# An attention and mixture kernel: two thirds of each product are issued ahead of the probability tile's turning

## The chip, the cores and the metric

One Trainium2 chip, of which the kernel uses one core. The metric is the time of one execution on the device in microseconds, and the median of several runs stands for a kernel. The profile is of one further execution.

## What is computed

Attention over 2 x 8 heads of 768 rows with 64 columns, in which a row sees only the rows of its own bucket; then two mixtures of experts over the 1536 x 512 result, one over all of its four experts and one over the best two of eight.

```python
q_bits = (np.einsum('bhsd,dk->bhsk', q, proj) > 0)
...
mask = q_bucket[:, :, :, None] == k_bucket[:, :, None, :]
scores = np.where(mask, scale * np.matmul(q, k.transpose(0, 1, 3, 2)), -1e9)
attn = np.exp(scores - np.max(scores, axis=-1, keepdims=True))
attn = attn / (np.sum(attn, axis=-1, keepdims=True) + 1e-09)
x = np.matmul(attn, v)
...
out += p[:, e:e + 1] * (np.maximum(x @ w1[e], 0.0) @ w2[e])      # first mixture, 4 experts
...
out[mask] += top2_w[mask, k, None] * (np.maximum(x[mask] @ w1[e], 0.0) @ w2[e])   # second, 8 experts
```

## The kernel before

Attention comes first, then the first mixture, then the second. Every value that goes into a matmul is split into a rounded upper part and the rest, so most products are made twice or three times.

**Tiles.** The 768 rows of a head are six tiles of 128 queries. One tile is one step; the steps are counted by n over all 96, by s = 0 to 11 within a pair of heads, and by i = 0 to 5 within a head (i is s modulo 6). The loop runs over eight pairs of heads, the first and the last written out and the six between them a hardware loop; the twelve steps of a pair are written out in each engine's program. The order of the work is that order by hand. Engines meet by semaphores.

**One tile's way.** TensorE makes the scores of a tile in `qk` (line 457, into psS, two buffers). VectorE takes the negative row maximum (`row_max`, line 650, negmax) and from it the scale and bias of the exponential (escale, ebias). ScalarE makes the exponential (`exp`, line 553, probs, two buffers). TensorE turns the 128 x 768 tile by six transposes in two banks of three (`turn`, line 469, psT), and adds to pt_ready behind each bank. ScalarE copies each bank, rounded, to pth (`high`, line 545), VectorE subtracts this from the bank and writes the rest to ptl (`low`, line 661). Only then may the next tile's turning write the bank (pt_lo).

**The product.** Three tiles are a half, m. When all three are turned, `pv` multiplies them with the values: six chunks with an upper and a lower part each, into psO, in three thirds of four matmuls (line 491), one third in each of the next three steps. The first third waits for the last `low` of the half, for the split values, and for the product before to be taken out of psO (o_summed). The second and third wait for nothing. The third adds to o_ready: then ScalarE takes the lower 64 rows (`take_low`, line 567, olow) and VectorE adds the upper ones (`combine`, line 677), GpSimd scales.

**Small jobs in psM.** One bank, psM, serves everything else, one job after the other, each waiting until the one before has been emptied (misc_freed). `misc_index` gives each step up to two places for them, slot 0 and slot 1: the preparation of later heads (`prep`, transposes of q and k in lines 440, taken by ScalarE in line 539, and their bits in line 444, taken by VectorE in line 642) and, at i = 1 and i = 4, the norm of a half (`norm`, line 478): the reciprocal of the row sums (`inverse` on VectorE, rinv, line 672) is turned, and ScalarE takes it (`take_norm`, line 561, rnorm). At i = 1 and i = 4 slot 0 holds the norm and slot 1 a preparation; else a step has slot 0 alone. The last two heads have no head after next to prepare.

**Order within a step before the change.** TensorE: scores of tile n + 2, turning of tile n, slot 0, one third of the product, slot 1. ScalarE: exponential of tile n + 1, `high` of tile n twice, slot 0, and in every third step `take_low`, then slot 1. VectorE: row maximum of tile n + 2, bits of slot 0, `low` of tile n twice, `inverse` in each step with s % 3 == 0, `combine` in each with s % 3 == 2, bits of slot 1. Third 0 of a product falls on i = 0 and 3, third 1 on i = 1 and 4, third 2 on i = 2 and 5.

The first mixture's first matmuls (line 1110) begin when the last pair's output has been split, which is after all of attention.

Of the kernel before, what the change touches and what calls it, by code (L numbers as in the profile page):

```python
# [125 lines left out]
def attention(nc, q, k, v, proj, xh, xl, ident, one, acc, unit, m):  # L126
# [4 lines left out]
    with ctx:  # L131
# [74 lines left out]
        def pairs(engine, body):  # L206

            body(0)
            with engine.Fori(1, PAIRS - 1) as pr:
                body(pr)  # L210
            body(PAIRS - 1)

        def is_last(pr):
            return isinstance(pr, int) and pr == PAIRS - 1

        def misc_at(pr, s, slot):

            if isinstance(pr, int):
                return MISC.get((pr * STEPS + s, slot))
            at = MISC.get((STEPS + s, slot))  # L220
            if at is None:
                return None
            index, what = at
            return (pr * MISC_PER_PAIR + (index - MISC_PER_PAIR),
                    what[:1] + ((pr * 2 + (what[1] - 2)) if what[0] == "prep" else
                                (pr * 4 + (what[1] - 4)),) + what[2:])
# [15 lines left out]
        def parity(what, s):  # L242
            return (s // QT + 1 + (s % QT >= 2)) % 2
# [180 lines left out]
        @block.tensor  # L424
        def _(pe):
            def wait_misc(index):
                pe.wait_ge(misc_freed, index)

            def prep(head, j, g, index, bank=psM):

                if bank is psM:
                    wait_misc(index)
                elif g >= 4:
                    wait_misc(4)
                if g < 4:
                    if g == 0:
                        pe.wait_ge(qk_split, head * 2 + 2)
                    for t in range(HT):
                        src = cat[j][:, g // 2, (g % 2) * HT + t, :]
                        mm = pe.transpose(bank[:, t * P:(t + 1) * P], src, ident[:])  # L440
                else:
                    cols = slice((g - 4) * HALF, (g - 3) * HALF)
                    for part in range(4):
                        mm = pe.matmul(bank[:, 0:HALF], pj[:, part, :], (qT, kN)[part // 2][j][:, cols],
                                       start=part == 0, stop=part == 3)
                mm.then_inc(misc_filled, 1)

            def qk(n, j, i, landed):

                if i == 0:  # L450
                    pe.wait_ge(copied[j], landed)
                if not isinstance(n, int) or n >= 2:
                    pe.wait_ge(probs_ready, n - 1)
                out, rows = psS[i % 2], slice(i * P, (i + 1) * P)
                for part, (a, b) in enumerate(((qT, k2), (qmask, kmask))):
                    for h in range(2):
                        mm = pe.matmul(out[:, h, 0:HALF], a[j][:, rows], b[j][:, h * HALF:(h + 1) * HALF],  # L457
                                       start=part == 0, stop=part == 1)
                mm.then_inc(scores_ready, 1)

            def turn(n, i):

                pe.wait_ge(probs_ready, n + 1)
                for b in range(2):
                    if not isinstance(n, int) or n >= 1:
                        pe.wait_ge(pt_lo, n * 2 + (b - 1))
                    for c in range(HT):
                        chunk = b * HT + c
                        mm = pe.transpose(psT[b][:, c * P:(c + 1) * P],  # L469
                                          probs[i % 2][:, chunk * P:(chunk + 1) * P], ident[:])  # L470
                    mm.then_inc(pt_ready, 1)

            def norm(m, par, index):

                wait_misc(index)
                pe.wait_ge(rinv_ready, m + 1)
                for t in range(HT):
                    mm = pe.transpose(psM[:, t * P:(t + 1) * P], rinv[:, par, t:t + 1].to_broadcast([P, P]),
                                      ident[:])
                mm.then_inc(misc_filled, 1)  # L480

            def pv(m, par, j, third, v_need):

                if third == 0:
                    pe.wait_ge(pt_lo, m * 6 + 6)
                    pe.wait_ge(v_split, v_need)
                    if not isinstance(m, int) or m >= 1:
                        pe.wait_ge(o_summed, m)
                for c in range(third * 2, third * 2 + 2):
                    for part, src in enumerate((pth, ptl)):  # L490
                        mm = pe.matmul(psO[:, 0:HALF], vcat[j][:, c, :], src[:, par, c, :],
                                       start=c == 0 and part == 0, stop=c == QT - 1 and part == 1)
                if third == 2:
                    mm.then_inc(o_ready, 1)

            pe.wait_ge(ident_ready, 2)
            for g in range(4):
                prep(0, 0, g, g, first_banks[g])
            pe.wait_ge(const_ready, N_CONST)
            for g in range(4, 6):  # L500
                prep(0, 0, g, g, first_banks[g % 4])
            for g in range(4):
                prep(1, 1, g, 6 + g)
            for t in range(2):
                qk(t, 0, t, COPIES * 16)

            def body(pr):
                last = is_last(pr)
                for s in range(STEPS):
                    n, i = pr * STEPS + s, s % QT  # L510
                    if not (last and s >= STEPS - 2):
                        j2, i2 = (s + 2) // QT % 2, (s + 2) % QT
                        qk(n + 2, j2, i2, (pr + (s + 2) // STEPS + 1) * (COPIES * 16))
                    turn(n, i)
                    for slot in range(2):
                        if slot == 1 and not (isinstance(pr, int) and pr == 0 and s < 3):
                            ms = s // 3 - 1
                            pv(pr * 4 + ms, ms % 2, ms // 2 % 2, s % 3, pr * 4 + (2 * (ms // 2) + 2))
                        at = misc_at(pr, s, slot)
                        if at is None:  # L520
                            continue
                        index, what = at
                        if what[0] == "prep":
                            prep(what[1], parity(what, s), what[2], index)
                        else:
                            norm(what[1], (s - 4) // 3 % 2, index)

            pairs(pe, body)
            norm(4 * PAIRS - 1, 1, MISC[HEADS * QT + 1, 0][0])
            for third in range(3):  # L530
                pv(4 * PAIRS - 1, 1, 1, third, 2 * HEADS)
# [1222 lines left out]
```

## Time and profile before

| what | value |
|---|---|
| median of three runs | 1273.49 us (1266.98 to 1278.01) |
| profiled execution, its own time | 1272.5 us |
| span of the profile | 1270.9 us |
| instructions in the span | 19819 |
| TensorE busy, matmuls | 1179.5 us (93%) |
| TensorE busy, weight loads | 1038.1 us (82%) |
| VectorE busy | 546.3 us (43%) |
| ScalarE busy | 416.7 us (33%) |
| GpSimd busy | 602.6 us (47%) |
| attention's row maxima | 96, from 23.7 to 288.5 us |

The shares are means over three parts of quite different kind, so they say little of attention; the rows below are from there. PE is TensorE's matmuls, PEld its weight loads (a matmul's weights are loaded beside the one before it), DVE is VectorE, ACT ScalarE, POOL GpSimd. A row in order of time gives the start in us, the length in us, the engine, the line, and what is written from what; a mark in brackets is the engine's idle time just before, and who ended it. Rows of one operation that follow each other are merged into one with a count. A start of a group of weight loads is taken as the start of its matmuls' work.

### The profile page before, as it was taken

The page shows a single profiled execution, that of the slowest core. Times are in us where ns is not written, and L with a number is a line of the kernel's source. Part 1 is how long each engine was busy: PE and PEld are TensorE (multiplying, and loading weights), DVE is VectorE, ACT ScalarE, POOL GpSimd, SP SyncE. Part 2 cuts the span into 40 slices and gives each one's busy share as a digit, 9 for nine tenths or more (in the row PEclk, how much of TensorE's full clock was granted, in tenths as well). Part 3 has the DMA queues.
Part 4 walks back from the last instruction along what each step waited for, and adds up shares of the span by engine and source line. Part 5 has one row for each costly group of instructions (what it writes and reads, how often), then busy time and mean ns, then how long its engine had stood idle before and what let it go on. Part 6 is the DMA issues. An engine that isn't in the chain of part 4 may idle for free.

```text
span 1270.9 us, 19819 instructions
## 1 busy us (share of the span) xinstructions
PE 1179.5 (93%) x6254; PEld 1038.1 (82%) x6255; DVE 546.3 (43%) x1165; ACT 416.7 (33%) x853; POOL 602.6 (47%) x302
## 2 busy tenths in 40 slices
PE   4999999996999999999999999986599999999991
PEld 4898898886999999999999999865478888888871
DVE  6999999994222222222222432454821111111112
ACT  3888888883111111111111111221122223222222
POOL 4345555545622222222222504255846896996813
PEclk9999999998999999999999999997889999999996
DMA  4333333332954141411010101123424443543436
GB/s 120 93 81 86 85 85 79 77 96 104 333 192 166 34 166 34 165 37 33 21 45 0 67 34 34 55 87 125 146 78 140 139 141 112 171 146 112 138 97 207
DMA packets 49562, 132.14 MB, mean 104 GB/s; under 512 B 6768, under 2 KB 12912, under 8 KB 46192
## 3 DMA queue, kind: packets, MB, share of 16 engines
q1 hardware_dynamic: 33984, 81.26, 20.2%
q0 software_dynamic: 11504, 43.00, 10.2%
q10 hardware_dynamic: 4032, 7.34, 1.5%
q8 instruction: 25, 0.41, 0.1%
q14 instruction: 17, 0.14, 0.0%
HBM read 73.77 MB, written 44.04 MB: 93 GB/s over the span
## 4 chain that ended last, share of the span: by engine, by line
PE 66%; POOL 4%; issue 3%; DVE 2%; DMA 1%; ACT 0%; POOLq 0%; ACTq 0%; DVEq 0%
PE m_psH L1110 21%; PE m_psY L1128 19%; PE sl_psH L1272 11%; PE sl_psY L1308 11%; POOL sorted_x L1033 2%; PE sl_psT L1291 2%; PE sl_psX L1281 1%; DVE rt_share L1634 1%; POOL m_raw L1096 1%; DMA m_rest<-sorted_y,rt_level 0%; DVE rt_first L1626 0%; DVE rt_levelf L1622 0%; POOL m_w2l L1017 0%; DVE rt_order L1624 0%; POOL m_w2h L91 0%
## 5 line engine op out<-in xcount | busy, mean ns | idle before, releaser
L1336 ACT ACTIVATE m_hh<-m_psH 128x384 fp32r<-128x384 f32 x128 | 63.0, 492 | 443.7 <-PE m_psH L1110 443.7
L1458 DVE SCALAR_TENSOR_TENSOR m_hl<-m_psH,m_hh 128x384 fp32r<-128x384 f32 x128 | 71.4, 558 | 202.8 <-ACT m_hh L1336 202.8
L1469 DVE SCALAR_TENSOR_TENSOR acc<-m_psY,m_gates,acc 128x512 f32<-128x512 f32 x84 | 62.8, 750 | 144.6 <-PE m_psY L1128 144.4
L91 POOL TENSOR_TENSOR m_w1h<-m_w1raw,one 128x2048 fp32r<-128x2048 f32 x8 | 28.8, 3601 | 187.7 <-PE m_psH L1110 180.5
L1110 PE MATMUL m_psH<-xh,m_w1h 128*128 128x384 f32 x512 | 110.8, 337 | 4.4 <-PEq L131 4.4
L1110 PE MATMUL m_psH<-xl,m_w1h 128*128 128x384 f32 x512 | 110.3, 336 | 0.0
L1110 PE MATMUL m_psH<-xh,m_w1l 128*128 128x384 f32 x512 | 110.0, 336 | 0.0
L91 POOL TENSOR_TENSOR m_w1h<-m_raw,one 128x2048 fp32r<-128x2048 f32 x16 | 57.6, 3602 | 105.2 <-ACT sl_y L1415 51.3
L1128 PE MATMUL m_psY<-m_w2h,m_hh 128*128 128x512 f32 x384 | 103.7, 392 | 0.0
L1128 PE MATMUL m_psY<-m_w2l,m_hh 128*128 128x512 f32 x384 | 103.4, 391 | 0.0
L1128 PE MATMUL m_psY<-m_w2h,m_hl 128*128 128x512 f32 x384 | 103.0, 390 | 0.0
L1693 DVE TENSOR_TENSOR sl_hl<-sl_psT,sl_hh 128x512 fp32r<-128x512 f32 x56 | 36.1, 686 | 154.1 <-ACT sl_hh L1408 154.1
L370 POOL TENSOR_TENSOR acc<-olow,rnorm 64x384 f32 (+1 forms) x32 | 32.5, 1017 | 141.8 <-DVE olow L677 141.8
L661 DVE TENSOR_TENSOR ptl<-psT,pth 128x384 fp32r<-128x384 f32 x192 | 97.1, 547 | 2.6 <-ACT pth L545 2.6
L553 ACT ACTIVATE probs<-psS,ebias,escale 128x768 f32<-128x768 f32 x96 | 95.5, 995 | 6.4 <-DVE ebias L655 3.4
L1110 PEld LDWEIGHTS m_psH<-xh,m_w1h 128*128 128x128 f32 x512 | 90.9, 189 | 7.1 <-issue 4.7
L650 DVE TENSOR_REDUCE negmax<-psS 128x1 f32<-128x768 f32 x96 | 91.3, 952 | 12.4 <-PE psS L457 11.8
L545 ACT ACTIVATE pth<-psT 128x384 fp32r<-128x384 f32 x192 | 85.0, 494 | 22.8 <-PE psT L469 22.3
L1110 PEld LDWEIGHTS m_psH<-xl,m_w1h 128*128 128x128 f32 x512 | 91.9, 189 | 0.0
L1110 PEld LDWEIGHTS m_psH<-xh,m_w1l 128*128 128x128 f32 x512 | 91.2, 189 | 0.0
L469 PE MATMUL psT<-ident,probs 128*128 128x128 f32 x576 | 82.9, 278 | 5.2 <-DVE ptl L661 4.6
L1128 PEld LDWEIGHTS m_psY<-m_w2l,m_hh 128*128 128x128 f32 x384 | 72.0, 188 | 15.6
(237 smaller groups left out, 2382.0 us busy)
## 6 DMA issues: line engine op xcount, KB each, us to landing
m_raw<-in_moe_w POOLq DMA_DIRECT2D x27, 1024.0 KB, 5.7
sorted_x<-zero SPq DMA_DIRECT2D x6, 4096.0 KB, 16.2
m_w1raw<-in_moe_w SPq DMA_DIRECT2D x8, 1024.0 KB, 5.0
m_w2raw<-in_moe_w SPq DMA_DIRECT2D x8, 1024.0 KB, 6.4
sl_xrow<-sorted_x SPq DMA_DIRECT2D x29, 256.0 KB, 2.7
sorted_y<-sl_y ACTq DMA_DIRECT2D x28, 256.0 KB, 2.0
k<-kN SPq DMA_DIRECT2D x32, 192.0 KB
m_raw<-in_moe_w SPq DMA_DIRECT2D x5, 1024.0 KB, 5.0
```

Source lines behind the costliest of these rows:

```text
L91: return pool.tensor_tensor(dst, src, ones_like(one, src), ALU.mult)
L469: mm = pe.transpose(psT[b][:, c * P:(c + 1) * P], probs[i % 2][:, chunk * P:(chunk + 1) * P], ident[:])
L545: act.activation(pth[:, par, b * HT:(b + 1) * HT, (i % HT) * P:(i % HT + 1) * P], psT[b][:, 0:HALF].rearrange("p (c q) -> p c q", c=HT), A ...
L553: act.activation(probs[i % 2][:].rearrange("p (h c) -> p h c", h=2), psS[i % 2][:, :, 0:HALF], ACT.Exp, bias=ebias[:, i % 2:i % 2 + 1], sc ...
L650: dve.tensor_reduce(negmax[:, at], psS[i % 2][:, :, 0:HALF], AX.XY, ALU.max, negate=True).then_inc(max_ready, 1)
L661: dve.tensor_tensor(ptl[at], psT[b][:, 0:HALF].rearrange("p (c q) -> p c q", c=HT), f(pth[at]), ALU.subtract).then_inc(pt_lo, 1)
L1110: mm = pe.matmul(psH[fc % 2][:, 0:HALF], w[u][:, c, fc * P:(fc + 1) * P], x[:, b * KC + c, cols], start=n + c == 0, stop=n == 2 and c == K ...
L1128: mm = pe.matmul(psY[tile][:], h[g % 2][:, c, tile * P:(tile + 1) * P], w[u][:, c, :], start=n + c == 0, stop=n == 2 and c == FC - 1)
L1272: mm = pe.matmul(ps_h[:, half, :], a[:, c, :], weight_at(w, par, c * F + half * DM), start=k + c == 0, stop=k == 2 and c == KC - 1)
L1308: mm = pe.matmul(ps_y[:], a[:, c, :], weight_at(w, par, c // 4 * 4096 + c % 4 * DM), start=k + c == 0, stop=k == 2 and c == FK - 1)
L1336: act.activation(hh[g % 2][:, fc, :], psH[fc % 2][:, 0:HALF], ACT.Relu).then_inc(h_hi, 1)
L1458: dve.scalar_tensor_tensor(hl[g % 2][:, fc, :], psH[fc % 2][:, 0:HALF], 0.0, f(hh[g % 2][:, fc, :]), ALU.max, ALU.subtract).then_inc(h_lo, 1)
```

## The change

In a step with s % 3 of 1 or 2, the third of the product is now issued directly behind the scores, ahead of the turning. In a step with s % 3 of 0 (the first third) it stays where it was, behind the turning and slot 0. In the first pair the first three steps have no product, as before. Every instruction, its waits and its signals are the same; only TensorE's order is another.

```diff
--- before.py
+++ after.py
@@ -511,11 +511,17 @@
                     if not (last and s >= STEPS - 2):
                         j2, i2 = (s + 2) // QT % 2, (s + 2) % QT
                         qk(n + 2, j2, i2, (pr + (s + 2) // STEPS + 1) * (COPIES * 16))
+                    def product():
+                        ms = s // 3 - 1
+                        pv(pr * 4 + ms, ms % 2, ms // 2 % 2, s % 3, pr * 4 + (2 * (ms // 2) + 2))
+
+                    started = not (isinstance(pr, int) and pr == 0 and s < 3)
+                    if started and s % 3 > 0:
+                        product()
                     turn(n, i)
                     for slot in range(2):
-                        if slot == 1 and not (isinstance(pr, int) and pr == 0 and s < 3):
-                            ms = s // 3 - 1
-                            pv(pr * 4 + ms, ms % 2, ms // 2 % 2, s % 3, pr * 4 + (2 * (ms // 2) + 2))
+                        if slot == 1 and started and s % 3 == 0:
+                            product()
                         at = misc_at(pr, s, slot)
                         if at is None:
                             continue
```

## Rows read from the trace of the kernel before

**Rows 1.** Busy time by stretch: us from the start, then each engine's.

```profile
100.00:200.00 100.00, 98.52 (x649) 89.43 (x648) 94.37 (x224) 85.59 (x190) 51.09 (x42) 1.00 0.35 87
...
420.00:600.00 180.00, 180.00 (x914) 164.10 (x913) 48.75 (x76) 21.16 (x43) 49.25 (x12) 1.00 0.23 83
```

**Rows 2.** Waits, 20 to 310 us: total us, times, longest.

```profile
DVE negmax L650 <- PE psS L457: 11.8, 17, 5.7
...
PEld psT L469 <- DVE ptl L661: 8.2, 22, 0.7
...
DVE olow L677 <- ACT olow L567: 6.8, 15, 3.3
```

**Rows 3.** Order of time, the combine at i = 2 one head earlier: start, length.

```profile
153.90 0.55 DVE L677 TENSOR_TENSOR olow<-psO,olow 64x384 f32<-64x384 f32 x1
```

**Rows 4.** Order of time, step i = 2 of a head.

```profile
167.75 0.36 PEld L457 LDWEIGHTS psS<-k,qT 128*128 128x128 f32 x2
...
168.47 0.75 PEld L469 LDWEIGHTS psT<-ident,probs 128*128 128x128 f32 x6
...
169.18 0.87 ACT L545 ACTIVATE pth<-psT 128x384 fp32r<-128x384 f32 x2 [0.89 <-PE psT L469]
...
169.52 0.19 PEld L491 LDWEIGHTS psO<-pth,vcat 128*128 128x128 f32 x1
...
170.03 1.01 DVE L661 TENSOR_TENSOR ptl<-psT,pth 128x384 fp32r<-128x384 f32 x2
...
170.16 0.36 PEld L457 LDWEIGHTS psS<-k,qT 128*128 128x128 f32 x2
...
170.53 0.49 ACT L567 ACTIVATE olow<-psO 64x384 f32<-64x384 f32 x1
...
171.05 0.55 DVE L677 TENSOR_TENSOR olow<-psO,olow 64x384 f32<-64x384 f32 x1
```

**Rows 5.** Order of time, step i = 4 of the same head.

```profile
172.55 0.36 PEld L457 LDWEIGHTS psS<-k,qT 128*128 128x128 f32 x2
...
173.29 0.77 PEld L469 LDWEIGHTS psT<-ident,probs 128*128 128x128 f32 x6
...
174.11 0.90 ACT L545 ACTIVATE pth<-psT 128x384 fp32r<-128x384 f32 x2
...
174.26 0.30 PEld L478 LDWEIGHTS psM<-ident,rinv 128*128 128x128 f32 x3 [0.20 <-DVE rinv L672]
...
174.85 0.49 ACT L561 ACTIVATE rnorm<-psM 64x384 f32<-64x384 f32 x1
...
175.39 0.31 PEld L440 LDWEIGHTS psM<-ident,cat 128*128 128x128 f32 x3 [0.21 <-ACT rnorm L561]
```

**Rows 6.** Order of time, step i = 5 of the same head.

```profile
175.67 0.30 PEld L457 LDWEIGHTS psS<-k,qT 128*128 128x128 f32 x2
...
176.31 0.75 PEld L469 LDWEIGHTS psT<-ident,probs 128*128 128x128 f32 x6
...
176.69 0.96 DVE L650 TENSOR_REDUCE negmax<-psS 128x1 f32<-128x768 f32 x1 [0.29 <-PE psS L457]
...
177.34 0.87 ACT L545 ACTIVATE pth<-psT 128x384 fp32r<-128x384 f32 x2
...
179.13 0.55 DVE L677 TENSOR_TENSOR olow<-psO,olow 64x384 f32<-64x384 f32 x1 [0.25 <-ACT olow L567]
```

**Rows 7.** Order of time, from the product at i = 0 to the preparation at i = 1.

```profile
162.93 0.19 PEld L491 LDWEIGHTS psO<-pth,vcat 128*128 128x128 f32 x1
...
163.62 0.36 PEld L457 LDWEIGHTS psS<-k,qT 128*128 128x128 f32 x2
...
164.94 0.31 PEld L469 LDWEIGHTS psT<-ident,probs 128*128 128x128 f32 x3 [0.61 <-DVE ptl L661]
...
165.93 0.30 PEld L478 LDWEIGHTS psM<-ident,rinv 128*128 128x128 f32 x3 [0.22 <-issue]
...
167.12 0.30 PEld L444 LDWEIGHTS psM<-qT,pj 128*128 128x128 f32 x2 [0.27 <-ACT rnorm L561]
```

## The prediction

> **What bounds the kernel now.** I read the busy time by stretch first. In 100 to 200 us, the middle of attention, TensorE shows 98.52 us of 100 at a granted clock of 1.00 (the 2.4 GHz level), its weight loads 89.43, VectorE 94.37, ScalarE 85.59; in the mixtures after it TensorE is busy 180.00 of 180.00 us [rows 1]. The reader is to see two things: in attention three engines are nearly full, so the order of their work decides; behind attention TensorE alone decides, and starts when attention ends, so a microsecond lost in attention is lost at the end.
>
> Next the waits between engines. VectorE waits little: 11.8 us for scores, of which 5.7 are one wait at the start, and 6.8 us for ScalarE's lower half of the output, 3.3 of them one wait at the end [rows 2]. That leaves some 10 us in 96 steps. TensorE waits 8.2 us, 22 times, at the turning, for VectorE to have emptied the bank [rows 2]. So VectorE has the least room.
>
> Then I followed one head in time. A head is six steps, which I call i = 0 to 5, and a turn of the pattern, from the combine of i = 2 to the next head's, takes 171.05 - 153.90 = 17.15 us [rows 3, 4]. Who released whom in this turn: the combine at i = 5 ends, VectorE runs on without a gap through i = 0 and 1 to the reciprocal, this lets TensorE do the norm turning, ScalarE empties it, the preparation follows, then the scores, and so on. The ring goes through all three engines; a delay at any link of it comes back each head.
>
> **What the change does to a step.** No instruction is added or removed. At i = 1, 2, 4, 5 the four matmuls of a product third go from behind the turning (and behind the first of the small jobs in psM) to ahead of it. They start no DMA, and these thirds wait on no semaphore. Their cost is 170.16 - 169.52 = 0.64 us behind transposes [rows 4] and 163.62 - 162.93 = 0.69 behind matmuls [rows 7]; ahead of the turning they stand behind the scores' matmuls, so I take 0.69. What is delayed by that is the turning and the psM job behind it; on ScalarE the copy "high" is queued on the turning with the small copies, "take_low" and the next exponential behind it; on VectorE "low" and what follows it. The signal o_ready of the last third comes earlier, but its taker on ScalarE stands behind "high" in order. SP's copies for the next heads wait for psM jobs and go at most a microsecond or so later, with several steps until their first reader.
>
> **i = 2.** Turning begins 0.72 after the scores (167.75, 168.47), "high" 0.71 after the turning, with ScalarE idle for 0.89 before it and waiting for just this [rows 4]. From "high" the order is rigid: take_low 1.35 later (170.53), combine 0.52 after that (171.05). VectorE came to the combine at 170.03 + 1.01 = 171.04, so nothing hides a delay. The turning goes to 169.16, "high" to 169.87, "low" to some 170.3 (half of the 0.87 for both halves of "high" later) and the combine to 171.74. **+0.69 us** for VectorE. It would be 0 if "high" had been kept by ScalarE, but the row names TensorE.
>
> **i = 3.** Order unchanged, but its first third waits for the combine (o_summed), whose end is now 171.74 + 0.55 = 172.29, so the third runs from some 0.08 later to 173.01 (with the 0.64). The scores of i = 4 come at 173.01 instead of 172.55 [rows 5], 0.46 late: less than the lag of 0.69.
>
> **i = 4.** This is the step in which the product covered something. Before: turning 173.29, norm turning 174.26 when the reciprocal is there, product, preparation at 175.39, after a further 0.21 of waiting until ScalarE has emptied the norm from psM [rows 5]. After: scores 173.01, product 173.74, turning 174.43, "high" 0.71 later at 175.14 (before it was 174.11 - 173.29 = 0.82, as ScalarE came late), the norm's copy 0.74 behind (as 174.11 to 174.85) at 175.88, the preparation 0.54 behind that (174.85 to 175.39) at 176.42. That is 1.03 late. 0.69 are the lag from i = 2, so this step adds **+0.34**. Bounds: if ScalarE came no later than now, 0; if nothing were given back by the missing product, the whole 0.69.
>
> **i = 5.** Scores follow the preparation by 0.28 (175.39, 175.67) and take 0.64 to the turning (176.31) [rows 5, 6]. "High" could have gone at 176.31 + 0.71 = 177.02 and went at 177.34 with no wait in its row, as ScalarE was not through with its own work: 0.32 of the shift is covered. After: 176.42 + 0.28 + 0.64 + 0.69 + 0.71 = 178.74. The combine follows "high" by 1.79 (177.34, 179.13) at 180.53 instead of 179.13: 1.40 late, so this step adds 1.40 - 1.03 = **+0.37**. The shortest possible is 0, the longest 0.69.
>
> **i = 0 and 1.** At i = 0 nothing moves. At i = 1 the turning waited until 164.94, its loads idle for 0.61, and stood 1.32 behind the scores at 163.62 [rows 7]; 0.72 + 0.69 = 1.41 fits but for 0.09. The norm turning at 165.93 has 0.22 of idle time before it (no releaser is named here; at i = 4 it is the reciprocal), and the preparation at 167.12 waits for ScalarE, so the 0.09 goes nowhere. The change fills the one wait that it could fill, and nobody was waiting for TensorE there. **0.**
>
> **Sum.** 0.69 + 0.34 + 0.37 = 1.40 us a head. Heads 0 to 13 prepare the head after next; heads 14 and 15 have no such jobs, TensorE has room there, and I count nothing (up to 0.69 each is possible). Head 0 has no product in its first three steps, so there it is 0.71. 13 x 1.40 + 0.71 = 18.9 us. The profiled execution took 1272.5 (span 1270.9, 1.6 around it), so 1291.4; the median of the three runs is 1273.5, 1.0 above it, so **1292**. They spread by 11 us; about 1% is what such a measurement can tell from no change.
>
> **A rule against this sum.** The wait at the turning is a row: 8.2 us [rows 2]. The Trainium skill ("Perfetto Trace Analysis", Optimization Strategies) says the goal is in general to keep the matmul engine busy; putting ready matmuls in front of a wait does just that. By that rule, those 8.2 us come back. The same page ("Identifying Performance Opportunities") tells to look for the gaps of the most-contended engine. By that, VectorE's gaps decide, and they grow here. The trace bears out the second: the gaps at VectorE name TensorE and ScalarE.
>
> **The rivals.**
> *Faster.* TensorE sets the pace and the waits at the turning are what it loses. For it: its busy time of 98.52 is the highest. Price: 8.2 us back, 1273.5 - 8.2 = **1265**. It decides if TensorE's order without waits takes longer than VectorE's per head. Against it: its waits are in each head, VectorE's are short, and i = 1, where the wait is, hangs on the reciprocal. Chance 0.06.
> *Little.* Only i = 2 costs, since its combine has no cover, and the lag is eaten at i = 4 and 5 by the gaps that VectorE has there, 0.29 ahead of the row maximum and 0.25 ahead of the combine [rows 6]: 13 x 0.69 = 9.0 is **1282**, and less the two gaps, 13 x 0.54 = 7.0, it is 1275.5. It holds if those gaps are slack and not links of the ring. Chance 0.22.
> *Dearer.* Each moved third at i = 2, 4 and 5 costs its whole 0.69, because preparation at i = 4 has lost its cover altogether and ScalarE finds no room: 13 + 14 + 14 = 41 times 0.69 is 28.3, **1302**. Chance 0.14.
> *My forecast*, 1286 to 1298: chance 0.58.
> That the order would not change on the engine is no case: the calls are issued in the order of the text.
>
> **How the numbers follow.** The range goes from 1278, which takes in the upper half of the little case, to 1303, the dearer one with 1 us. Left out are the faster case and half of the little one, some 0.17. Slower by over 1% means above 1286.2: the forecast and the dearer case, 0.72, less a little for the scatter of the runs, 0.70. Faster by over 1%, below 1260.8, needs more than the 8.2 us: 0.03. The rest, 0.27, is within 1%.
>
> **What would show it.** In the new trace the turn of a head takes 18.5 us instead of 17.15. ScalarE's idle time before "high" at i = 2 grows from 0.89 to 1.6. VectorE waits for "high" at "low" of i = 2 and 5, which these rows don't have, by 0.2 to 0.4 us, and for ScalarE's lower half at both. TensorE waits at i = 4 between the norm and the preparation for 0.9 us instead of 0.2, and at i = 1 no more for VectorE ahead of the turning. The mixtures keep their length. I am wrong if "high" at i = 2 keeps its distance from the scores, if the combine stays the next thing after "low" on VectorE without a gap, or if the lag of one head is gone in the next.

## The result and the profile after

The changed kernel took 1289.82 us (median of four runs, 1286.74 to 1292.92) against 1270.3 for the kernel before (four runs); the ratio is 1.0145, with a 95% interval of 1.0086 to 1.0204. It is slower by 19.5 us; the forecast was 18.9 more and 1292 in all. The size of the 19.5 is not sharp: the four runs of before range from 1266.98 to 1278.01, and against the medians of the later runs of before, 1274.5 and 1273.0, the changed kernel is slower by 15 to 17 us. The profile after has a span of 1287.0 us.

Busy time by stretch, after: start and end of the stretch, its length, then busy time of matmuls, weight loads, VectorE, ScalarE, GpSimd, the granted clock, and DMA.

```profile
100.00:200.00 100.00, 92.81 (x598) 83.22 (x597) 88.94 (x209) 79.71 (x174) 49.64 (x39) 1.00 0.31 78
...
420.00:600.00 180.00, 180.00 (x917) 164.45 (x916) 48.58 (x76) 21.66 (x44) 41.05 (x10) 1.00 0.26 96
```

Against [rows 1], all three engines of attention have lost: TensorE from 98.52 to 92.81 us of 100, VectorE from 94.37 to 88.94, ScalarE from 85.59 to 79.71. The clock is 1.00 in both, so no instruction is slower; there is more waiting. The mixtures are as full as before.

The waits from 20 to 325 us, after: total us, times, longest.

```profile
ACT pth L551 <- PE psT L469: 41.4, 63, 1.7
DVE negmax L656 <- PE psS L457: 16.6, 17, 5.7
PEld psM L440 <- ACT rnorm L567: 12.7, 14, 0.9
DVE olow L683 <- ACT olow L573: 12.3, 28, 5.4
PEld psM L444 <- ACT rnorm L567: 11.9, 14, 0.9
...
DVE ptl L667 <- ACT pth L551: 10.4, 30, 2.2
...
PEld psT L469 <- DVE ptl L667: 4.3, 28, 0.2
```

The same waits before, from 20 to 310 us, where [rows 2] does not have them:

```profile
ACT pth L545 <- PE psT L469: 22.3, 32, 1.4
...
PEld psM L440 <- ACT rnorm L561: 3.2, 14, 0.3
PEld psM L444 <- ACT rnorm L561: 3.2, 14, 0.3
...
DVE ptl L661 <- ACT pth L545: 2.6, 1, 2.6
```

Against these and [rows 2], TensorE's waits at the turning are halved, from 8.2 to 4.3 us. The change fills such waits. But VectorE now waits 12.3 instead of 6.8 us for the lower half of the output, 16.6 instead of 11.8 for scores, and 10.4 us for "high", 30 times, instead of 2.6, once. TensorE itself waits 12.7 and 11.9 us between a norm and the preparation behind it (3.2 each before), and ScalarE 41.4 us for the turning (22.3 before). One wait has shrunk, and those of all three engines elsewhere have grown.

Step i = 2 in order of time, after (one head earlier than [rows 4]):

```profile
159.92 0.36 PEld L457 LDWEIGHTS psS<-k,qT 128*128 128x128 f32 x2
...
160.61 0.19 PEld L491 LDWEIGHTS psO<-pth,vcat 128*128 128x128 f32 x1
...
161.30 0.75 PEld L469 LDWEIGHTS psT<-ident,probs 128*128 128x128 f32 x6
...
162.00 0.87 ACT L551 ACTIVATE pth<-psT 128x384 fp32r<-128x384 f32 x2 [1.50 <-PE psT L469]
...
162.53 1.02 DVE L667 TENSOR_TENSOR ptl<-psT,pth 128x384 fp32r<-128x384 f32 x2 [0.28 <-ACT pth L551]
...
163.29 0.49 ACT L573 ACTIVATE olow<-psO 64x384 f32<-64x384 f32 x1
...
163.81 0.55 DVE L683 TENSOR_TENSOR olow<-psO,olow 64x384 f32<-64x384 f32 x1 [0.25 <-ACT olow L573]
```

Scores, product, turning: 159.92, 160.61, 161.30, so the turning comes 1.38 behind the scores, against 0.72 in [rows 4]. ScalarE stands idle for 1.50 instead of 0.89, and everything behind follows at nearly the old distances: take_low 1.29 after "high" (1.35 before), combine 0.52 after that. VectorE waits twice, 0.28 ahead of "low" and 0.25 ahead of the combine.

Step i = 4 of the same head, after:

```profile
165.10 0.37 PEld L457 LDWEIGHTS psS<-k,qT 128*128 128x128 f32 x2
...
165.82 0.19 PEld L491 LDWEIGHTS psO<-pth,vcat 128*128 128x128 f32 x1
...
166.51 0.75 PEld L469 LDWEIGHTS psT<-ident,probs 128*128 128x128 f32 x6
...
167.21 0.87 ACT L551 ACTIVATE pth<-psT 128x384 fp32r<-128x384 f32 x2 [0.21 <-PE psT L469]
167.23 0.35 PEld L478 LDWEIGHTS psM<-ident,rinv 128*128 128x128 f32 x3
...
167.97 0.48 ACT L567 ACTIVATE rnorm<-psM 64x384 f32<-64x384 f32 x1
...
168.50 0.31 PEld L440 LDWEIGHTS psM<-ident,cat 128*128 128x128 f32 x3 [0.91 <-ACT rnorm L567]
```

The norm stands directly ahead of the preparation, and TensorE's weight loads are idle for 0.91 between them, with nothing to do until ScalarE has emptied psM; in [rows 5] it was 0.21, since the product lay between. The preparation comes 168.50 - 163.81 = 4.69 us behind the combine; before, 175.39 - 171.05 = 4.34.

Step i = 5 of the same head, after:

```profile
168.77 0.30 PEld L457 LDWEIGHTS psS<-k,qT 128*128 128x128 f32 x2
...
170.13 0.75 PEld L469 LDWEIGHTS psT<-ident,probs 128*128 128x128 f32 x6
...
170.83 0.87 ACT L551 ACTIVATE pth<-psT 128x384 fp32r<-128x384 f32 x2 [0.28 <-PE psT L469]
...
171.35 1.02 DVE L667 TENSOR_TENSOR ptl<-psT,pth 128x384 fp32r<-128x384 f32 x2 [0.29 <-ACT pth L551]
...
172.63 0.55 DVE L683 TENSOR_TENSOR olow<-psO,olow 64x384 f32<-64x384 f32 x1 [0.25 <-ACT olow L573]
```

Here too "high" waits for the turning (0.28; no wait in [rows 6]), "low" for "high" (0.29) and the combine for take_low. From the preparation to the combine it is 172.63 - 168.50 = 4.13 us, before 179.13 - 175.39 = 3.74.

From i = 0 to i = 1, after, where the change fills a wait:

```profile
174.06 0.36 PEld L457 LDWEIGHTS psS<-k,qT 128*128 128x128 f32 x2
...
174.76 0.19 PEld L491 LDWEIGHTS psO<-pth,vcat 128*128 128x128 f32 x1
...
175.58 0.31 PEld L469 LDWEIGHTS psT<-ident,probs 128*128 128x128 f32 x3
...
176.58 0.30 PEld L478 LDWEIGHTS psM<-ident,rinv 128*128 128x128 f32 x3 [0.22 <-issue]
...
177.78 0.30 PEld L444 LDWEIGHTS psM<-qT,pj 128*128 128x128 f32 x2 [0.90 <-ACT rnorm L567]
```

The turning has no wait in its row any more (0.61 in [rows 7]). The preparation at 177.78 has one of 0.90 instead, and it comes 177.78 - 174.06 = 3.72 us behind the scores, before 167.12 - 163.62 = 3.50; but counted from the combine at i = 5, behind which VectorE runs on to the reciprocal, it is 177.78 - 172.63 = 5.15, against 167.12 - 161.98 = 5.14 before. The wait was moved, not won. The combines at i = 5 before the change, ahead of those at 153.90 and 171.05:

```profile
145.06 0.55 DVE L677 TENSOR_TENSOR olow<-psO,olow 64x384 f32<-64x384 f32 x1 [0.25 <-ACT olow L567]
...
161.98 0.55 DVE L677 TENSOR_TENSOR olow<-psO,olow 64x384 f32<-64x384 f32 x1 [0.25 <-ACT olow L567]
```

After the change, three more combines: at i = 2, at i = 5 of the same head, and at i = 2 two heads behind the first:

```profile
145.50 0.55 DVE L683 TENSOR_TENSOR olow<-psO,olow 64x384 f32<-64x384 f32 x1 [0.26 <-ACT olow L573]
...
154.34 0.55 DVE L683 TENSOR_TENSOR olow<-psO,olow 64x384 f32<-64x384 f32 x1 [0.26 <-ACT olow L573]
...
182.30 0.55 DVE L683 TENSOR_TENSOR olow<-psO,olow 64x384 f32<-64x384 f32 x1 [0.26 <-ACT olow L573]
```

For this head it is 182.30 - 163.81 = 18.49 us, against 17.15 before.

### The profile page after: what moved, and what is told of

Read it like the earlier page. It is cut to its first block, busy times and chain, and to the rows that moved or that the text cites. A ratio compares the mean times of both kernels' runs of the same rounds, so it can differ in the third digit from the quotient of the medians.

```text
span 1287.0 us, 19819 instructions
## 1 busy us (share of the span) xinstructions
PE 1185.2 (92%) x6254; PEld 1041.1 (81%) x6255; DVE 544.8 (42%) x1165; ACT 419.1 (33%) x853; POOL 602.6 (47%) x302
## 4 chain that ended last, share of the span: by engine, by line
PE 69%; DVE 3%; POOL 1%; issue 1%; DMA 1%; ACT 0%; POOLq 0%; ACTq 0%; DVEq 0%
PE m_psH L1116 21%; PE m_psY L1134 20%; PE sl_psH L1278 12%; PE sl_psY L1314 12%; PE sl_psT L1297 2%; PE sl_psX L1287 1%; POOL m_raw L1102 1%; PE rt_psQ L1168 0%; DMA m_rest<-sorted_y,rt_level 0%; DVE rt_level L1631 0%; DVE rt_share L1641 0%; PE rt_psX L1156 0%; PE rt_psQ L1190 0%; DVE rt_levelf L1628 0%; DVE rt_gate L1637 0%
## 5 line engine op out<-in xcount | busy, mean ns | idle before, releaser
L667 DVE TENSOR_TENSOR ptl<-psT,pth 128x384 fp32r<-128x384 f32 x192 | 97.5, 549 | 10.5 <-ACT pth L551 10.4
L656 DVE TENSOR_REDUCE negmax<-psS 128x1 f32<-128x768 f32 x96 | 91.4, 952 | 17.2 <-PE psS L457 16.6
L551 ACT ACTIVATE pth<-psT 128x384 fp32r<-128x384 f32 x192 | 84.0, 488 | 41.7 <-PE psT L469 41.4
L469 PE MATMUL psT<-ident,probs 128*128 128x128 f32 x576 | 85.5, 280 | 2.0 <-DVE ptl L667 2.0
```

What stands on the lines that cost most here:

```text
L469: mm = pe.transpose(psT[b][:, c * P:(c + 1) * P], probs[i % 2][:, chunk * P:(chunk + 1) * P], ident[:])
L551: act.activation(pth[:, par, b * HT:(b + 1) * HT, (i % HT) * P:(i % HT + 1) * P], psT[b][:, 0:HALF].rearrange("p (c q) -> p c q", c=HT), A ...
L656: dve.tensor_reduce(negmax[:, at], psS[i % 2][:, :, 0:HALF], AX.XY, ALU.max, negate=True).then_inc(max_ready, 1)
L667: dve.tensor_tensor(ptl[at], psT[b][:, 0:HALF].rearrange("p (c q) -> p c q", c=HT), f(pth[at]), ALU.subtract).then_inc(pt_lo, 1)
```

## The experiments

The total scatters by several us from run to run, so each run is read by a second measure as well: the time of two heads in the middle of attention, from one combine at i = 2 to the second next (a round of the loop, since heads alternate, 16.93 and 17.15 us before). Within one profile it repeats to 0.1 us. It is 34.07 us for the kernel before and 36.77 for the changed one, as means over the middle of attention: 1.35 more a head. In the rows it is 182.30 - 145.50 = 36.80 after, and before, up to the combine at 171.05 [rows 4], 171.05 - 136.97 = 34.08:

```profile
136.97 0.55 DVE L677 TENSOR_TENSOR olow<-psO,olow 64x384 f32<-64x384 f32 x1
```

| kernel | ahead of the turning | two heads, us | more a head | median us | ratio to before, interval |
|---|---|---|---|---|---|
| before | nothing | 34.07 | | | |
| changed | i = 1, 2, 4, 5 | 36.77 | 1.35 | 1289.8 | 1.0145 (1.0086 to 1.0204) |
| e1 | i = 2, 5 | 36.09 | 1.01 | 1288.8 | 1.0120 (1.0074 to 1.0166) |
| e2 | i = 1, 4 | 35.22 | 0.57 | 1281.6 | 1.0055 (1.0033 to 1.0078) |
| e3 | i = 1 | 34.10 | 0.01 | 1274.4 | 1.0001 (0.9983 to 1.0019) |
| e4 | as changed, take_low early | 36.67 | 1.30 | 1291.6 | 1.0144 (1.0102 to 1.0185) |
| e5 | i = 2 | 35.26 | 0.60 | 1281.2 | 1.0066 (1.0040 to 1.0091) |
| e6 | i = 5 | 34.84 | 0.38 | 1279.4 | 1.0045 (1.0028 to 1.0061) |
| e7 | half of i = 1, 2, 4, 5 | 34.70 | 0.31 | 1277.4 | 1.0034 (1.0012 to 1.0057) |
| e8 | nothing, take_low early at i = 5 | 33.55 | -0.26 | 1269.1 | 0.9967 (0.9950 to 0.9984) |

The runs of before beside e1 to e4 have a median of 1274.5 us (19 runs), beside e5 to e8 1273.0 (24 runs). The theory is that of the prediction: the later turning delays a chain in the fixed orders of ScalarE and VectorE. Its main rival is the lost cover in psM.

The edits of e1 to e7 are shown against the changed kernel, that of e8 against the kernel before.

**e1: the last third alone.**

```diff
-                    if started and s % 3 > 0:
+                    ahead = s % 3 == 2
+                    if started and ahead:
                         product()
...
-                        if slot == 1 and started and s % 3 == 0:
+                        if slot == 1 and started and not ahead:
                             product()
```

> Only the last third of each product (i = 2 and 5) goes ahead of the turning; the second third (i = 1 and 4) stays behind it as before. Theory (the turning is late, so high, low, take_low and combine are late): i = 2 costs 0.60 us a head as the changed kernel's trace shows, i = 5 costs 0.69 less the 0.32 that ScalarE's own work covers, 0.37; i = 4 nothing more. A head takes 17.15 + 0.97 = 18.12 us, the kernel 13 us more than the kernel before. Rival (lost cover: all of the loss is that the preparation at i = 1 and 4 waits for the norm to be emptied from psM): no difference, a head at 17.15 us.

Two heads took 36.09 us, 1.01 more a head, and the kernel 14.3 us more than the runs of before beside it. Three quarters of the loss are here, in steps that hold no norm. So the lost cover can't be the whole of it.

**e2: the second third alone.**

```diff
+                    ahead = s % 3 == 1
```

> Only the second third (i = 1 and 4) goes ahead of the turning; the last third (i = 2 and 5) stays behind it as before. Theory: i = 1 costs nothing, since TensorE waited there anyway; i = 4 costs 0.59 us a head, more than the 0.35 seen in the changed kernel, because there is no lag from i = 2 in which 0.23 disappears. A head takes 17.74 us, the kernel 8 us more than before. Rival (lost cover): the whole 1.34 us a head, 18 us more than before.

0.57 a head and 7.0 us. Since i = 1 alone costs nothing (e3), this is the cost of i = 4, where the later turning and the lost cover act together; no run parts them. It is dearer alone than in company: 1.01 + 0.57 = 1.58, the two together 1.35. The difference of 0.23 fits the room at i = 3: when the combine at i = 2 is late, TensorE is less late, and the scores of i = 4 come 165.10 - 163.81 = 1.29 us behind that combine instead of 172.55 - 171.05 = 1.50 (1.51 in e2).

**e3: the second third at i = 1 alone, into the wait.**

```diff
+                    ahead = i == 1
```

> Only the second third at i = 1 goes ahead of the turning, the one place where TensorE stood waiting for VectorE ahead of it (0.6 us in each head). Theory: no difference within 2 us, a head at 17.15 to 17.2 us, the wait gone from the turning and back between norm and preparation as 0.9 us instead of 0.27. Rival (TensorE sets the pace, and its waits are what can be won): 0.6 us a head, 8 us faster, a head at 16.55 us.

Nothing: a ratio of 1.0001, and 34.10 us for two heads. In the waits from 100 to 260 us, the preparation that waits is now the one at i = 1 (line 444, 0.9 us each), while at i = 4 (line 440) it is still at 0.2, and TensorE waits no more for VectorE ahead of the turning:

```profile
PEld psM L444 <- ACT rnorm L568: 8.9, 10, 0.9
...
DVE negmax L657 <- PE psS L457: 2.6, 9, 0.3
...
PEld psM L440 <- ACT rnorm L568: 1.9, 9, 0.2
```

**e4: the changed kernel, take_low ahead of "high".**

```diff
+                    if s % 3 == 2 and not (first and s < 3):
+                        take_low(pr * 4 + (s // 3 - 1))
                     for b in range(2):
                         high(n, b, s // 3 % 2, i)
                     for slot in range(2):
-                        if slot == 1 and s % 3 == 2 and not (first and s < 3):
-                            take_low(pr * 4 + (s // 3 - 1))
```

> The changed kernel, and ScalarE's take_low (the lower half of the output) is issued ahead of high instead of behind it and the small copy, in the steps i = 2 and 5. Theory (ScalarE's fixed order behind the late turning delays the combine): at i = 2 take_low goes into the 1.5 us in which ScalarE waits for the turning, VectorE's 0.25 us ahead of the combine disappear and 0.28 ahead of low stay; at i = 5 nothing is won, since take_low must there wait for the product and pushes high. A head takes 18.2 to 18.25 instead of 18.49 us, the kernel 15 us more than before instead of 19. Rival (take_low's place has no part in it): 18.49 us a head, 19 more than before.

A miss. Two heads took 36.67 instead of 36.77 us, 0.05 a head where 0.25 were expected. Step i = 2 shows why:

```profile
143.79 0.75 PEld L469 LDWEIGHTS psT<-ident,probs 128*128 128x128 f32 x6
...
144.16 0.49 ACT L573 ACTIVATE olow<-psO 64x384 f32<-64x384 f32 x1 [1.23 <-PE psO L491]
...
144.68 0.87 ACT L551 ACTIVATE pth<-psT 128x384 fp32r<-128x384 f32 x2
...
145.20 1.02 DVE L667 TENSOR_TENSOR ptl<-psT,pth 128x384 fp32r<-128x384 f32 x2 [0.47 <-ACT pth L551]
...
146.14 0.54 DVE L683 TENSOR_TENSOR olow<-psO,olow 64x384 f32<-64x384 f32 x1
```

The combine now follows "low" without a wait, as expected. But take_low could not go into ScalarE's long wait: released by the product, it starts only 0.37 after the turning has begun (143.79, 144.16), and then holds "high" until 144.68, 0.89 behind the turning instead of 0.70. So "low" waits 0.47 instead of 0.28, and what was won at the combine is lost there. Ahead of "high", take_low is no repair for a late turning. Its place in e8, between "high" and the small copy, was not run on the changed kernel.

**e5 and e6: the last third at i = 2 alone, and at i = 5 alone.**

```diff
+                    ahead = i == 2          # e5
+                    ahead = i == 5          # e6
```

> Only the last third at i = 2 goes ahead of the turning; the kernel before otherwise. Theory: the turning late by 0.69, take_low and combine behind it on ScalarE and VectorE late by 0.60, and nothing covers that: two heads take 34.07 + 1.20 = 35.27 us, the kernel 8 us more than before. Rival (VectorE's later gaps at i = 5, 0.29 and 0.25, eat the lag): 34.2 us for two heads, no difference.

> Only the last third at i = 5 goes ahead of the turning. Theory: 0.69 late, of which ScalarE's own exponential covers 0.32: 0.37 a head, two heads 34.07 + 0.74 = 34.81 us, the kernel 5 us more than before. Rival (the same price at each place where the turning is moved): 0.60 a head as at i = 2, two heads 35.27 us, 8 us more.

0.60 and 0.38 a head; together 0.98, and e1 has 1.01. At i = 2 nothing covers the delay; at i = 5 ScalarE's exponential covers a part. The gaps that VectorE has at i = 5 ate none of the lag of i = 2: e5 still has a wait of 0.25 ahead of the combine there, in each head:

```profile
168.57 0.55 DVE L684 TENSOR_TENSOR olow<-psO,olow 64x384 f32<-64x384 f32 x1 [0.25 <-ACT olow L574]
```

**e7: half of each moved third ahead, half behind.**

```diff
-                for c in range(third * 2, third * 2 + 2):
+                for c in [third * 2 + half for half in halves]:
...
                     if started and s % 3 > 0:
-                        product()
+                        product((0,))
...
-                        if slot == 1 and started and s % 3 == 0:
-                            product()
+                        if slot == 1 and started:
+                            product((1,) if s % 3 > 0 else (0, 1))
```

> Of each moved third two of the four matmuls go ahead of the turning and two stay at their old place. Theory (slack, then delay): the turning is 0.35 late instead of 0.69. At i = 2 that goes through whole to the combine, 0.3 a head; at i = 4 ScalarE's exponential and the two matmuls that still stand between norm and preparation cover all of it, 0; at i = 5 ScalarE's 0.32 cover it but for 0.04. 0.3 to 0.35 a head, two heads 34.7 us, the kernel 4 to 5 us more than before. Rival (the loss is in proportion to what is moved): half of 1.35, two heads 35.4 us, 9 us more.

0.31 a head, less than a quarter of 1.35, for half of the matmuls. The loss is not a price for each matmul moved; a delay less the room that each place has fits it. In its waits from 100 to 260 us the preparation waits 0.6 behind the norm instead of 0.9:

```profile
PEld psM L444 <- ACT rnorm L568: 5.8, 10, 0.6
...
PEld psM L440 <- ACT rnorm L568: 5.1, 9, 0.6
DVE olow L684 <- ACT olow L574: 4.6, 18, 0.3
```

**e8: the kernel before, take_low ahead of the small copy at i = 5.**

```diff
                     for slot in range(2):
-                        if slot == 1 and s % 3 == 2 and not (first and s < 3):
+                        if slot == int(i == 2) and s % 3 == 2 and not (first and s < 3):
                             take_low(pr * 4 + (s // 3 - 1))
```

> The kernel before, with TensorE's old order; on ScalarE at i = 5 take_low is issued ahead of the small copy instead of behind it. Theory (VectorE's gap of 0.25 us ahead of the combine at i = 5 is a link of the ring and comes from ScalarE's order): the gap goes, 0.25 a head, two heads 33.57 instead of 34.07 us, 3 to 4 us less than before, at the edge of what five rounds can tell. Rival (the gap is slack that another link would refill): 34.07 us for two heads, no difference.

Two heads took 33.55 instead of 34.07 us, and the kernel 3.9 us less: a ratio of 0.9967, whose interval (0.9950 to 0.9984) leaves 1 out. The combines at i = 2, 5 and two heads on, without a wait in their rows:

```profile
137.90 0.55 DVE L677 TENSOR_TENSOR olow<-psO,olow 64x384 f32<-64x384 f32 x1
...
145.74 0.55 DVE L677 TENSOR_TENSOR olow<-psO,olow 64x384 f32<-64x384 f32 x1
...
171.44 0.55 DVE L677 TENSOR_TENSOR olow<-psO,olow 64x384 f32<-64x384 f32 x1
```

This version beats the kernel before by a third of a per cent and the changed one by more. It doesn't touch TensorE's order: what was won lay in the order of ScalarE, ahead of a gap of VectorE.

## Why the prediction was right

- **What bounds.** VectorE, and the ring through ScalarE and TensorE. Borne out twice: a wait of TensorE filled is worth nothing (e3), a gap of VectorE closed is worth its whole length (e8: 0.26 a head for a gap of 0.25).
- **i = 2**, forecast 0.69, measured 0.60 alone (e5) and 0.63 in company (163.81 - 154.34 = 9.47 from the combine at i = 5 of the head before, against 153.90 - 145.06 = 8.84 before). A little off in size: the turning was 0.66 late, and take_low followed "high" by 1.29 instead of 1.35.
- **i = 4**, forecast 0.34, measured 4.69 - 4.34 = 0.35. That the first third at i = 3 would wait for the combine and so give back a part was in the sum; e2, without the lag, has the full 0.57. The lateness of that third, put at 0.08 without a row, was 164.47 - 163.81 - 0.55 = 0.11.
- **i = 5**, forecast 0.37, measured 4.13 - 3.74 = 0.39, alone 0.38 (e6).
- **i = 0 and 1**, forecast 0, measured 0.01 (5.15 against 5.14) and 0.01 alone (e3).
- **The sum.** 1.40 a head, measured 1.35. To the last row maximum of attention it was forecast as 18.9 us; that came at 307.5 us instead of 288.5, 19.0 later. This is closer than its parts, and in that it is luck: 13 heads at 1.35 make 17.5 instead of 18.2, 1.2 was lost up to the combine of head 0 (44.11 us instead of 42.93), which had been put at 0.71, and 0.4 in head 14, which had been put at 0. Head 0 has no lag from i = 2, so 0.57 as in e2 would have fitted there better than 0.34, which makes 0.94 of the 1.2; the rest is not explained. The mixtures began at 327.9 us instead of 307.2, 20.7 later, and the span ended 16.1 later. The further 1.7 at the mixtures' start were in no term of the sum: the product behind the last turning ran at half the clock in this execution, 0.50 granted (the 1.2 GHz level), with 3.7 us from its first matmul to its last (319.31 to 322.98), where before it had 1.00 and 2.0 us (300.46 to 302.48):

```profile
319.20:323.00 3.80, 3.80 (x15) 3.79 (x13) 0.00 (x0) 0.48 (x1) 0.21 (x1) 0.50 0.00 0
```

  The same product before; this stretch holds nearly all of it:

```profile
300.30:302.40 2.10, 2.10 (x14) 2.10 (x14) 0.00 (x0) 0.49 (x1) 0.53 (x1) 1.00 0.00 0
```

  TensorE's weight loads had been idle just before it for 2.49 us, before the change for 1.89, and at the norm ahead of that for 3.6 in both. Whether the order has a part in the clock is open: this product had 0.50 to 0.55 in the three profiles in which the whole second third at i = 4 is moved (the changed kernel, e2, e4) and 1.00 in the other seven, but each kernel has one profile. The 4.6 us by which the span ended earlier again are scatter: from the start of the mixtures to the end of the span it took 963.7 us before, 959.1 after, and 956.9 to 964.4 in the eight experiments, none of which changes anything there.
- **The rivals.** *Faster* fell with e3. *Little*, in which the gaps at i = 5 eat the lag, fell with e5. *Dearer*, the whole 0.69 at each place, fell with e6 and e7. The rule by which filling the matmul engine's waits pays, as the prediction read it, did not hold here: the wait at the turning went from 8.2 to 4.3 us and the kernel lost 19.5. The other sentence of the Trainium skill ("Perfetto Trace Analysis", Identifying Performance Opportunities), to look at the gaps of the most-contended engine, agrees with e8.

What stays open is why ScalarE's and VectorE's chain, once late, never runs faster: their floor per head was not measured. e8's two heads at 33.55 us still show waits of VectorE for scores of 0.3 once a head.

## What to carry to other kernels

An engine's wait is worth filling only if somebody waits for that engine afterwards; follow the chain from the wait to the next row of the engine that has the least room, and see whether it starts earlier. Work that stands between two users of one buffer is cover for the handover, and moving it away can have a price even if it waits for nothing itself (here at i = 4, not at i = 1). When an order goes around a ring, add up the delay at each place less the room there, per turn; that sum held here to 4%, and it is read from a profile's repeating period far more sharply than from the total.

## What was not expected of the hardware

- The heads alternate: 16.93 and 17.15 us in the kernel before, 18.3 and 18.5 in the changed one. Only two heads together repeat to 0.1 us.
- Handing over between ScalarE and VectorE takes next to nothing in these rows: take_low ends at 163.29 + 0.49 = 163.78 and the combine starts at 163.81.
- The part behind attention, the same instructions in all ten profiles, varies by 7.5 us (956.9 to 964.4); the granted clock over the whole span was 0.969 to 0.975 in them. A change of a few us shows in the period of a loop and hardly in one total.
